# Attention before two expert layers: which engine adds 1e-9 to the softmax sums, and when ScalarE casts the next k and q

## What was changed

VectorE's add of 1e-9 to the six sums of a head goes. ScalarE does it in place behind the head's last exponential, after a drain, and raises a new semaphore, for which VectorE's reciprocal waits. ScalarE's casts of the next k and q move from g = 4, 5 and 10, 11 to g = 2, 3 and 8, 9. The waits inside the casts stay as they were.

```diff
@@ -1064,6 +1065,9 @@
                 act.activation(probs[g % 2][:, 0:width(g)], masked_scores[g % 2][:, 0:width(g)], ACT.Exp,
                                bias=neg_max[g % 2][:], scale=-1.0, accum_out=prob_sum[a][:, i:i + 1]
                                ).then_inc(exp_done, 1)
+                if i == QB - 1:
+                    act.drain()
+                    act.activation(prob_sum[a][:], prob_sum[a][:], ACT.Copy, bias=1e-9).then_inc(sums_kept, 1)
 
             def copy_probs(n, g):
                 act.wait_ge(pt_ready, n * G + g + 3)
@@ -1087,10 +1091,10 @@
                     if g % 2 == 0:
                         copy_probs(n, g)
 
-                    if g in (4, 10) and not last:
+                    if g in (2, 8) and not last:
                         act.wait_ge(scores_ready, n * G + (g // QB + 1) * QB)
                         high_k(n + 1, g // QB)
-                    if g in (5, 11) and not last:
+                    if g in (3, 9) and not last:
                         high_q(g // QB)
 
             for a in range(2):
@@ -1266,9 +1270,7 @@
 
             def normalize(n, a):
 
-                dve.wait_ge(exp_done, n * G + (a + 1) * QB + 2)
-                dve.tensor_scalar(prob_sum[a][:], prob_sum[a][:], 1e-9, None, ALU.add)
-                dve.drain()
+                dve.wait_ge(sums_kept, n * 2 + a + 1)
                 dve.reciprocal(prob_sum[a][:], prob_sum[a][:])
                 dve.drain()
                 dve.wait_ge(pv_done, n * G + (a + 1) * QB + 2)
```

More of the change, by code:

```diff
@@ L263, in attention_then_two_moes @@
         pv_done = sem("pv_done")
+        sums_kept = sem("sums_kept")
         normed = sem("normed")
```

## The program it belongs to

```python
scores = scale * np.matmul(q, k.transpose(0, 1, 3, 2))
keep = is_sink | in_window            # rel in 0..127, or position under 4
scores = np.where(keep, scores, -1000000000.0)
scores = scores - np.max(scores, axis=-1, keepdims=True)
a = np.exp(scores)
a = a / (np.sum(a, axis=-1, keepdims=True) + 1e-09)
attn_out = np.matmul(a, v)
x = attn_out.transpose(0, 2, 1, 3).reshape(B * S, H * D)
x = _moe_ref(x=x, **moe_kwargs)
return _moe2_ref(x=x, **moe2_kwargs)
```

## Baseline

| what | before |
|---|---|
| median of 3 runs | 1071.23 us |
| the profiled execution's own time | 1072.43 us |
| its span | 1070.7 us |
| TensorE matmuls busy | 948.1 us (89%) |
| VectorE busy | 601.9 us (56%) |
| ScalarE busy | 459.9 us (43%) |
| GpSimd busy | 502.9 us (47%) |
| in 46 to 340 us (294 us): TensorE, VectorE, ScalarE, GpSimd busy | 249.99, 194.34, 176.99, 109.13 us |
| granted TensorE clock in 46 to 340 us, share of full speed | 0.85 |
| ScalarE's exponential (L1064) waiting for the mask (L1258), in 46 to 340 us | 64.4 us |
| TensorE's transposes (L761) waiting for the exponential, in 46 to 340 us | 24.8 us |

### Its profile

The page is one execution under the profiler, slowest core; times in us unless marked ns, Lnnn a source line. Parts: engine busy times, 40 slices in busy tenths (PEclk is TensorE's granted clock), DMA queues, the critical chain, the costliest instruction groups (busy, mean ns, idle before and its releaser), DMA issues.

```text
span 1070.7 us, 21418 instructions
## 1 busy us (share of the span) xinstructions
PE 948.1 (89%) x6387; PEld 828.0 (77%) x6388; DVE 601.9 (56%) x1952; ACT 459.9 (43%) x1018; POOL 502.9 (47%) x465
## 2 busy tenths in 40 slices
PE   4989999899947999999999999236999999999997
PEld 4878889898835888887788887225888888887996
DVE  2676666656675555567555557377565565652110
ACT  4566666666643333335333335012433533444431
POOL 7344444444304322223432225124966968769771
PEclk9899898979876999999999999556999999999999
DMA  7556565656437311111411110043335323443510
GB/s 167 144 152 161 142 161 143 160 147 163 111 111 265 118 54 45 40 39 62 174 49 39 49 39 29 26 158 109 119 102 204 118 108 125 149 159 111 180 65 29
DMA packets 59505, 121.09 MB, mean 113 GB/s; under 512 B 8144, under 2 KB 24656, under 8 KB 59472
## 3 DMA queue, kind: packets, MB, share of 16 engines
q1 hardware_dynamic: 50256, 93.28, 29.3%
q0 software_dynamic: 9216, 27.39, 7.5%
HBM read 100.60 MB, written 20.04 MB: 113 GB/s over the span
## 4 chain that ended last, share of the span: by engine, by line
PE 70%; issue 8%; DVE 7%; DVEq 5%; DMA 3%; POOL 3%; ACT 2%; SPq 1%; POOLq 0%; ACTq 0%
PE ps_bank L1005 5%; PE ps_bank L1021 5%; PE ps_bank L871 4%; PE ps_bank L852 4%; PE ps_bank L854 4%; PE ps_bank L853 4%; PE ps_bank L872 4%; PE ps_bank L873 4%; PE ps_bank L1023 4%; PE ps_bank L1022 4%; PE ps_bank L1006 4%; PE ps_bank L1007 4%; PE ps_bank L761 3%; DVEq L1271 3%; PE ps_bank L910 2%
## 5 line engine op out<-in xcount | busy, mean ns | idle before, releaser
L1480 DVE CUSTOM_DVE_ANT_0 sb_moved<-ps_bank,sb_gate_row 128x512 bf16<-128x512 f32 x208 | 131.0, 686 | 87.1 <-ACT ps_bank L1141 82.3
L537 POOL TENSOR_TENSOR sb_kl<-sb_k_raw,sb_kh 128x768 fp32r<-128x768 f32 x32 | 58.5, 1827 | 153.5 <-ACT sb_kh L1077 153.4
L1064 ACT ACTIVATE sb_probs<-sb_masked,sb_neg_max 128x260 f32<-128x260 f32 (+1 forms) x192 | 94.4, 492 | 76.6 <-DVE sb_neg_max L1258 70.4
L1258 DVE CUSTOM_DVE_ANT_0 sb_masked<-ps_bank,sb_mask 128x260 f32<-128x260 f32 (+1 forms) x192 | 75.7, 406 | 65.6 <-PE ps_bank L750 48.8
L625 POOL TENSOR_TENSOR sb_w2l<-sb_w_raw,sb_w2h 128x1024 fp32r<-128x1024 f32 x44 | 105.8, 2419 | 8.4 <-ACT sb_w2h L1118 4.6
L761 PE MATMUL ps_bank<-sb_ident,sb_probs 128*128 128x128 f32 x352 | 82.6, 313 | 25.7 <-ACT sb_probs L1064 25.4
L678 POOL TENSOR_TENSOR sb_w1l<-sb_w_raw,sb_w1h 128x1024 fp32r<-128x1024 f32 x32 | 76.5, 2414 | 39.0 <-ACT sb_w1h L1113 38.8
L1005 PE MATMUL ps_bank<-sb_xh,sb_w1h 128*128 128x384 f32 x256 | 91.5, 357 | 2.8 <-ACT sb_h L1186 2.3
L871 PE MATMUL ps_bank<-sb_w2h,sb_hh 128*128 128x512 f32 x208 | 86.7, 417 | 3.2 <-issue 3.2
L852 PE MATMUL ps_bank<-sb_w1h,sb_xh 128*128 128x512 f32 x208 | 84.8, 408 | 2.1 <-DVE sb_xl L1467 1.7
L1007 PE MATMUL ps_bank<-sb_xh,sb_w1l 128*128 128x384 f32 x256 | 86.6, 338 | 0.0
(11 more groups left out here) (304 smaller groups left out, 2457.5 us busy)
## 6 DMA issues: line engine op xcount, KB each, us to landing
sb_w_raw<-w1b SPq DMA_DIRECT2D x8, 2048.0 KB
sb_w_raw<-w2b SPq DMA_DIRECT2D x8, 2048.0 KB, 10.2
sb_q_raw<-qT SPq DMA_DIRECT2D x64, 192.0 KB, 3.4
sb_k_raw<-kT SPq DMA_DIRECT2D x64, 192.0 KB, 3.7
sb_v<-v_tiles SPq DMA_DIRECT2D x32, 216.0 KB
sb_vt_raw<-vT SPq DMA_DIRECT2D x32, 192.0 KB, 3.8
x_rows<-sb_x_pair SPq DMA_DIRECT2D x16, 384.0 KB, 3.6
sb_w_raw<-w1a SPq DMA_DIRECT2D x3, 2048.0 KB, 7.7
```

Of the source, the lines that this page charges most:

```text
L1480: dve.tensor_tensor_reduce(product_rows[:, x], y_shown[:], gate_row[:, x], 1.0, 0.0, ALU.mult, ALU.add, logits_sum[:, x:x + 1])
```

## Expected

The prediction took the attention stage's dependence loop, with TensorE nearly full but stalled behind VectorE's add, as the bound. 32 us off and 6 us on made 26 us faster: 1045 us, range 1026 to 1064.

## Timing with the edit

Change in run time: -4.7%.

The kernel after took 1020.71 us (median of 4 runs, 1019.21 to 1022.12) against 1070.84 us before: a ratio of 0.953, with a 95% interval of 0.951 to 0.955.

The account below looks back on a forecast made before the run.

Parts of the forecast that it names:

- the add waits for GpSimd: Attention stage, VectorE's add of 1e-9: held beside GpSimd's q subtraction, 1.61 us against 0.16 us with GpSimd idle.
- 32 us off: Attention stage: taking the add off VectorE removes TensorE's wait for its drain, 3% of the span, about 32 us.
- nothing or little: TensorE's clock: shorter stalls may save some, but nothing or little was counted for it.
- The prediction's reason for ignoring the clock: Attention stage: the casts keep their own stall of ScalarE, so nothing or little was counted for the clock.
- 6 us on for ScalarE's work: ScalarE, between last exponential and next copy: 32 small operations and drains, 10 to 13 us, about half on the path.
- counted as making sure: Casts moved two tiles up: should put GpSimd's work ahead of the first head's normalization in any case; no separate size.
- The rival, a slower kernel at 1084 us: Casts plus ScalarE's add make one longer stall, clock falls, reciprocal inherits the wait: 13 us on, nothing off; slower: chance 0.06.
- the sum: Whole kernel: 32 us off for the wait, 6 us on for ScalarE's work, 26 us faster.

## Review

### Why the prediction was half right

**The step "the add waits for GpSimd" was right.** Before, VectorE's add of six elements took 0.16 us at 11 of the 32 heads and about 1.5 us or more at 20. With casts moved so that GpSimd's subtraction was over before the add came, and nothing else changed, the add took 0.16 us at all 32 heads and the kernel 1023.0 us instead of 1070.8. With the add left in its place but in a form that also writes its accumulator, it took 0.15 us and the kernel 1024.6 us. As a sum of two SBUF tensors it took 1.51 us in the median and the kernel 1070.0 us.

**The step "32 us off", for the waiting, was nearly right as waiting, and wrong as the gain.** It was read off the chain that ended last, 3% of the span. The waiting was 28.4 us (33.5 us of busy add less 32 times 0.16). From the first to the last normalization it left TensorE idle for 18 to 22 us more than in kernels without it.

**The step that failed is that for the clock: the prediction saw that shorter stalls of TensorE might save some of it, and counted "nothing or little".** It is the larger half of the outcome. From the first to the last normalization both kernels run the same 1927 matmuls; before, they were busy for 251.1 us at a mean granted clock of 0.88, after for 217.9 us at 1.00. These 33 us and 18.5 us of idle time are the whole gain of 52 us in this stretch; measured by the kernel with only the add moved, which ran at 1.00 too, they are 27 and 22 us. The main cause of the measured time is thus: behind waits of VectorE for GpSimd, TensorE ran out of work for 0.8 to 1.5 us at a time, and behind such gaps the clock stood at 1.2 instead of 2.4 GHz, for a quarter of the stage. That idle TensorE does it is shown by filling the gaps. A kernel with a 1.68 us stall added on VectorE in every pair of heads ran at 0.82 and took 1082.2 us; with useless matmuls in the gap it ran at 1.00 and took 1056.1 us. The Trainium skill, page TensorE: Matmul & The Clock Gate, Part 1, says that the throttled clock is the default and that activity releases it. These two runs agree with that rule, 0.82 without and 1.00 with the activity. Which gaps bring the clock down stays open: with a stall of 0.40 us on VectorE at every head, TensorE idled for 1.0 us in every pair and the clock stayed at 1.00.

The prediction's reason for ignoring the clock was that the casts keep a stall of ScalarE of their own. It fell: in the kernel with the casts at their old place and no waiting add the clock was 1.00 too.

**The step "6 us on for ScalarE's work" was too high.** With the casts at their old place, the kernel with the add on ScalarE took 1023.7 us and one with no add at all 1024.8 us. With the casts moved up the pair was 1020.7 and 1018.2 us. So it costs 0 to 2.5 us, as ScalarE has idle time there.

**The casts were counted as making sure, and are a cure of their own.** Moving the add alone gave 47 us, moving the casts alone 48 us, both 50 us. Half of the change would have done.

**The rival, a slower kernel at 1084 us, was wrong in its main point.** It had the casts and the add on ScalarE make one longer stall, while the reciprocal that stays on VectorE inherits the wait for GpSimd. The reciprocal doesn't inherit it: in the kernel with only the add moved it ran beside GpSimd's subtraction and took 0.18 us at every one of 32 heads.

**What the sum couldn't have shown.** Waiting and clock depend on each other. With three useless matmuls at each of two places in a pair where TensorE had stood idle, and nothing else changed in the kernel before, the clock rose from 0.88 to 0.99, but the waiting rose from 28 to 38 us, with 28 heads held in place of 20, and the time fell only to 1060.4 us. The filling itself was 27 us of matmuls, part of it in time that was idle anyway. So holding the clock brought 9 us and not 27 to 33; taking the wait away brought both parts.

### What to carry to other kernels

When TensorE is nearly full, price a stall of a neighbouring engine in both currencies: the idle time of TensorE, and the matmuls that then run at half clock. A granted clock under 1.00 says that the second is being paid; one of 1.00 does not say that a further stall is free of it. Here stalls of 0.9 to 1.7 us, added to a kernel at 1.00, cost 2.3 to 2.9 times themselves, and one of 0.4 us cost 0.6 of itself.

A tiny VectorE instruction that takes 1.5 us instead of 0.16 us, and ends when a GpSimd instruction ends, is probably held by it. Try another form or another engine, or move GpSimd's work out of its way; here each of the three was enough by itself.

### What the runs showed that I had not expected

- Useless matmuls made a kernel faster: 39 us more of them in the stretch took 26 us off the time, 1082.2 to 1056.1 us.
- Two stalls of 0.91 us in a pair of heads cost more than one of 1.68 us: 85.7 against 61.5 us. Both TensorE's idle time (41 against 25 us, in gaps of up to 2.5 against 1.25 us in all pairs but the last) and its busy time (272 against 260 us) are larger. Why was not tried.
- A gap of 1.0 us of TensorE in every pair left the clock at 1.00, where gaps of 0.7 and 0.84 us, 9 us apart, had a fall of the clock behind them.
- Writing out an accumulator that nobody reads freed an instruction: 0.15 us for the add and 0.08 us for the read of the accumulator, instead of 1.5 us in the median.
